# Chunked decaying attention: one of two decay products moves from VectorE to GpSimd

## What was changed

VectorE's product into `kt` is now GpSimd's, on the same operands. It waits for `b` of its chunk, for k, and for the products of the chunk before; TensorE waits for `kt_done` as well as `qt_done`, and SyncE waits for it before it loads over k. All of GpSimd's constants from `levels()` on stand behind its attention loop, ahead of the weight additions `add_1(0)`, `add_2(0)`; a semaphore `coarse_set` tells VectorE that those of the first search are there. ScalarE makes `f` of chunk n + 2 ahead of its copies of y and of the logits of chunk n - 1. The five products of the identity with itself ahead of `inside`, in two chunks of each batch, are gone.

```diff
@@ -39,7 +39,6 @@
     PARTS = P // (B * H)
     DE = D // PARTS
     PER_STEP = 5
-    FILL_EDGE = 5
     STORE_LAG = 5
 
 
@@ -337,6 +336,7 @@
         theta_spread = [sem("next_theta_spread"), sem("fine_theta_spread"), sem("first_theta_spread")]
         vec_round = [sem("next_vec_step"), sem("fine_vec_step")]
         levels_made = sem("levels_made")
+        coarse_set = sem("coarse_set")
         levels_set = sem("levels_set")
         floored_set = sem("floored_set")
         theta_set = sem("theta_set")
@@ -580,6 +580,7 @@
                     sp.wait_ge(f_done, n - SLOTS + 1)
                     load_z(n, s, D)
                     sp.wait_ge(qt_done, n - SLOTS + 1)
+                    sp.wait_ge(kt_done, n - SLOTS + 1)
                     load_qk(n, s, D)
                     if not first or c > SLOTS:
                         sp.wait_ge(y_done, n - SLOTS)
@@ -666,7 +667,6 @@
             def next_ends():
                 made(nc.gpsimd.tensor_scalar(starts_of[:], group[:], is_lev[:, 0:1], None, ALU.mult))
                 made(nc.gpsimd.tensor_scalar(theta[:, 1:2], is_lev[:, 0:1], NOT_FULL, None, ALU.mult))
-                nc.gpsimd.memset(floor_at[:, 0:1], -FLOOR).then_inc(levels_set, 1)
                 nc.gpsimd.memset(floor_at[:, 2:3], FLOOR).then_inc(levels_set, 1)
                 nc.gpsimd.memset(not_full[:], -NOT_FULL).then_inc(levels_set, 1)
 
@@ -690,6 +690,8 @@
                 for kind, width in enumerate((COARSE_WIDTH, WIDTH)):
                     starts = group[:].rearrange("p (e l) -> p e l", l=LEVELS)[:, :, 0]
                     made(nc.gpsimd.tensor_scalar(last_step[:, kind, :], starts, width[-1], None, ALU.mult))
+
+                nc.gpsimd.memset(floor_at[:, 0:1], -FLOOR).then_inc(coarse_set, 1)
 
             def levels():
                 pool.wait_ge(ready, 1)
@@ -710,25 +712,12 @@
                 if n % NC == 0 and n > 0:
                     pool.wait_ge(lowest_done, n // NC + 1)
                 nc.gpsimd.tensor_copy(total[:, n % NC], after[:, :, 0]).then_inc(total_kept, 1)
-                if n == 0:
-                    levels()
-                if n == 1:
-                    coarse_starts()
-                    coarse_steps()
-                if n > 1:
-                    pool.wait_ge(b_done, n + 1)
-                if n == 2:
-                    coarse_groups()
-                if n == 3:
-                    next_starts()
-                if n == 4:
-                    next_steps()
-                if n == 5:
-                    next_groups()
-                if n == 6:
-                    next_bits()
-                if n == 7:
-                    next_ends()
+                pool.wait_ge(b_done, n + 1)
+                s = n % NC % SLOTS
+                pool.wait_ge(qk_loaded[s], n // NC * (32 * NC // SLOTS) + 32 * (n % NC // SLOTS + 1))
+                if n > 0:
+                    pool.wait_ge(a_done, 2 * n)
+                nc.gpsimd.tensor_tensor(kt[:, n % 2, :, :], zqk[:, s, 2], after[:, :, 1:C + 1], ALU.mult).then_inc(kt_done, 1)
                 if n % NC:
                     b, c = n // NC, n % NC - 1
                     pool.wait_ge(u_copied, b * (NC - 1) + c + 1)
@@ -743,6 +732,16 @@
                     pool.wait_ge(total_kept, n + 1)
                     pool.wait_ge(y_done, b * NC + c)
                     nc.gpsimd.tensor_tensor(sdec[:, 1 - c % 2], state[:], total[:, n % NC, :, None].to_broadcast([P, NP, D]), ALU.mult).then_inc(sdec_done, 1)
+
+            levels()
+            coarse_starts()
+            coarse_steps()
+            coarse_groups()
+            next_starts()
+            next_steps()
+            next_groups()
+            next_bits()
+            next_ends()
 
             def add_1(e):
                 nc.gpsimd.dma_start(w_lo[:, 0:COL_W2], w12_dram[e, :, 0:COL_W2], accum_op=ALU.add, max_dma_last_dim=6144).then_inc(w1_lo, 16)
@@ -857,11 +856,11 @@
                         act.wait_ge(ks_turned, bi * (NC - 1) + c + 1)
                         nc.scalar.copy(ks[:].rearrange("p h d -> p (h d)"), pt).then_inc(ks_done, 1)
                     if older:
-                        y_over(bi if c > 0 else bi - 1, (c - 1) % NC, n - 1)
                         if splitting:
                             act.wait_ge(w_first_hi, n - PIECE_LAG + 1)
                         if ahead:
                             decay(bi + (c + 2) // NC, (c + 2) % NC)
+                        y_over(bi if c > 0 else bi - 1, (c - 1) % NC, n - 1)
                     if c < NC - 1:
                         act.wait_ge(u_done, bi * (NC - 1) + c + 1)
                         if older:
@@ -899,7 +898,7 @@
                         nc.scalar.activation(junk[:, 1, :], vt[1], ACT.Sign, bias=thr[:, k % 2:k % 2 + 1], scale=-1.0,
                                              accum_out=sgn[:]).then_inc(act_counted[kind], 1)
                     if kind == 2:
-                        act.wait_ge(levels_set, 3)
+                        act.wait_ge(levels_set, 2)
                         start_next(theta_spread[2], 1, 1)
                     expand(r + 1)
                 return body
@@ -1047,7 +1046,6 @@
                 dve.wait_ge(qk_loaded[c % SLOTS], bi * (32 * NC // SLOTS) + 32 * (c // SLOTS + 1))
                 dve.wait_ge(b_done, n + 1)
 
-                nc.vector.tensor_tensor(kt[:, c % 2, :, :], zqk[:, c % SLOTS, 2], after[:, :, 1:C + 1], ALU.mult).then_inc(kt_done, 1)
                 nc.vector.tensor_tensor(qt[:, c % 2, :, :], zqk[:, c % SLOTS, 1], b[:, :, 1:C + 1], ALU.mult).then_inc(qt_done, 1)
 
             def sum_logits(tiles, kept):
@@ -1094,7 +1092,7 @@
 
             dve.wait_ge(l_copied, 2)
             dve.wait_ge(y_done, NT)
-            dve.wait_ge(levels_set, 3)
+            dve.wait_ge(ready, 1)
 
             then(nc.vector.tensor_reduce(hi[:, 0:1], flat(L), AX.X, ALU.max))
             then(nc.vector.tensor_reduce(hi[:, 1:2], flat(L), AX.X, ALU.min))
@@ -1226,6 +1224,7 @@
                 prepare(r + 1)
                 assert steps[0] == FINE_STEPS, steps
 
+            dve.wait_ge(coarse_set, 1)
             a_round(2, COARSE, 1, 1)
             reject(1)
             before = steps[0]
@@ -1316,9 +1315,6 @@
             def inside(n, c, final=False):
 
                 out = py_last if final else py
-                if not final and c in (0, NC - 1):
-                    for i in range(FILL_EDGE):
-                        nc.tensor.matmul(pt[:, 0:P], ident[:], ident[:], start=True, stop=True)
                 pe.wait_ge(at_done, 2 * n + 2)
                 if not final and (not isinstance(n, int) or n >= 1):
                     pe.wait_ge(yT_copied, n)
@@ -1353,6 +1349,7 @@
                         if not (last and c == NC - 1):
                             earlier(n - 1, (c - 1) % NC, i)
 
+                    pe.wait_ge(kt_done, n + 1)
                     pe.wait_ge(qt_done, n + 1)
                     if older:
                         pe.wait_ge(at_done, 2 * n)
@@ -1467,7 +1464,7 @@
                 turn_v(r + 1)
 
             turn_v(1, False)
-            pe.wait_ge(levels_set, 3)
+            pe.wait_ge(levels_set, 2)
             searches(2, COARSE)(1, 1)
             rounds(pe, (next_search, searches(1, PASSES)))
             pe.wait_ge(ohh_tile_set, 1)
```

## The computation

```python
# attention: B, H, S, D = 4, 8, 768, 48
f = 1 / (1 + exp(-f_logit))
for t in range(S):
    state = f[:, :, t, :, None] * state + einsum('bhd,bhe->bhde', k[:, :, t], v[:, :, t])
    y[:, :, t] = einsum('bhd,bhde->bhe', q[:, :, t], state)
x = y.transpose(0, 2, 1, 3).reshape(3072, 384)
# experts: 8 of width 1024, at most 384 tokens each
logits = x @ w_gate        # (token, expert) pairs are taken from the largest logit down;
                           # a token goes to the first expert that has room
out[mask] = maximum(x[mask] @ w1[e], 0) @ w2[e]
# last: d_ff = 2048
h = out @ w_in
result = (h * cos(h)) @ w_out
```

## The kernel as it stood

| what | before |
|---|---|
| median of 3 runs | 838.42 us |
| profiled execution, its own time | 843.49 us |
| its span | 841.8 us |
| busy over the span: PE, DVE, ACT, POOL | 795.9, 483.2, 467.1, 117.1 us |
| 20 to 60 us: busy PE, DVE, ACT, POOL | 39.30, 38.92, 29.68, 17.26 us |
| 60 to 100 us: busy PE, DVE, ACT, POOL | 39.08, 39.48, 31.32, 8.40 us |
| last `at` of attention starts | 130.02 us |
| last token gather lands | 219.65 us |

### Its profile

One profiled execution on the slowest core, in us unless ns is written; L12 is line 12 of the kernel. 1 busy time (PEld: TensorE's weight loads), 2 busy tenths in 40 slices (PEclk: granted clock), 3 DMA queues, 4 the chain that ended last, 5 costly groups with the idle time before them and its releaser, 6 DMA issues.

```text
span 841.8 us, 15676 instructions
## 1 busy us (share of the span) xinstructions
PE 795.9 (95%) x5684; PEld 770.6 (92%) x5684; DVE 483.2 (57%) x974; ACT 467.1 (55%) x889; POOL 117.1 (14%) x200
## 2 busy tenths in 40 slices
PE   4999997786899999999999999999999999999995
PEld 4888886776899999999999999999999999999994
DVE  7999996767226625551763466156426725561662
ACT  3777774546438725941773386268428734942542
POOL 6521222000300020102012000201110120001001
PEclk9999998967899999999999999999999999999998
DMA  9898987910660714343272416144331814250000
GB/s 203 238 260 255 242 233 163 284 33 1 140 201 18 148 57 151 74 77 110 95 140 62 153 21 128 56 149 89 79 126 61 149 56 149 51 98 29 1 1 28
DMA packets 27801, 97.10 MB, mean 115 GB/s; under 512 B 4400, under 2 KB 10544, under 8 KB 25840
## 3 DMA queue, kind: packets, MB, share of 16 engines
q0 software_dynamic: 8480, 40.90, 23.0%
q1 hardware_dynamic: 19280, 55.66, 21.8%
HBM read 87.11 MB, written 9.44 MB: 115 GB/s over the span
## 4 chain that ended last, share of the span: by engine, by line
PE 76%; DVE 5%; issue 1%; ACT 1%; POOL 0%; DMA 0%; DVEq 0%; ACTq 0%; POOLq 0%
PE ps L1494 24%; PE ps L1496 24%; PE ps L1495 24%; PE ps L1417 3%; PE ps L1489 1%; DVE junk L1176 1%; DVE junk L1155 1%; DVE ohl L1250 0%; ACT junk L920 0%; DMA xg<-x_rows,idx 0%; DVE nth L1117 0%; PE ps L1313 0%; DVE Vx L1127 0%; POOL xg L765 0%; DVE at L1077 0%
## 5 line engine op out<-in xcount | busy, mean ns | idle before, releaser
L1494 PE MATMUL ps<-m_hi,w_hi 128*128 128x384 f32 x384 | 130.8, 341 | 0.2 <-DVE m_lo L1275 0.2
L1496 PE MATMUL ps<-w_hi,h_lo 128*128 128x384 f32 x384 | 129.7, 338 | 0.0
L1495 PE MATMUL ps<-w_lo,h_hi 128*128 128x384 f32 x384 | 129.3, 337 | 0.0
L1495 PE MATMUL ps<-m_lo,w_hi 128*128 128x384 f32 x384 | 129.1, 336 | 0.0
L1496 PE MATMUL ps<-m_hi,w_lo 128*128 128x384 f32 x384 | 129.0, 336 | 0.0
L1494 PE MATMUL ps<-w_hi,h_hi 128*128 128x384 f32 x384 | 128.9, 336 | 0.0
L1262 DVE SCALAR_TENSOR_TENSOR h_lo<-ps,h_hi 128x384 fp32r<-128x384 f32 x64 | 35.7, 558 | 152.0 <-ACT h_hi L946 152.0
L946 ACT ACTIVATE h_hi<-ps 128x384 fp32r<-128x384 f32 x64 | 31.5, 492 | 145.6 <-PE ps L1496 145.6
L1282 DVE TENSOR_TENSOR h_lo<-turn,h_hi 128x384 fp32r<-128x384 f32 x128 | 71.0, 555 | 57.6 <-ACT h_hi L969 57.6
L979 ACT ACTIVATE turn<-ps,quarter 128x384 f32<-128x384 f32 x128 | 73.8, 577 | 46.1 <-PE ps L1496 46.0
L973 ACT ACTIVATE turn<-turn 128x384 f32<-128x384 f32 x128 | 67.6, 528 | 42.6 <-DVE turn L1292 42.6
(11 more groups left out here) (241 smaller groups left out, 1539.4 us busy)
## 6 DMA issues: line engine op xcount, KB each, us to landing
w_lo<-in_w_dram POOLq DMA_DIRECT2D x16, 1536.0 KB, 11.0
w_raw<-in_w_dram SPq DMA_DIRECT2D x14, 1536.0 KB, 7.3
zqk<-in_zqk_dram SPq DMA_DIRECT2D x42, 192.0 KB, 3.7
w_raw<-in_wfirst_dram SPq DMA_DIRECT2D x24, 256.0 KB, 4.6
w_lo<-in_wfirst_dram POOLq DMA_DIRECT2D x2, 3072.0 KB, 25.9
vin<-in_vrow_dram SPq DMA_DIRECT2D x24, 192.0 KB, 4.2
x_rows<-y SPq DMA_DIRECT2D x24, 192.0 KB, 4.0
zqk<-in_zqk_dram SPq DMA_DIRECT2D x42, 96.0 KB, 3.8
```

The costliest lines, as they stand in the source:

```text
L1494: nc.tensor.matmul(out, w[0], x[0], start=first, stop=False)
L1495: nc.tensor.matmul(out, w[0], x[1], start=False, stop=False)
L1496: return nc.tensor.matmul(out, w[1], x[0], start=False, stop=last)
```

## Expected

It took VectorE to bound attention, with TensorE and the DMA close behind; 0.35 us less on each of some 22 chunks, about 8 us, with routing unchanged, gave 831 us, range 825 to 837.

## Timing with the edit

New time over old: 0.995, so faster.

The kernel now takes 834.85 us, the median of 20 runs (830.41 to 838.26); the kernel before took 837.99 us in 20 runs of the same series. The ratio is 0.995, with a 95% interval of 0.9934 to 0.9965: faster by 3 us by the medians and by 4 us by the ratio.

What follows compares the result with a forecast made beforehand.

Steps and rivals of the forecast that it cites:

- VectorE as the bound: In attention: VectorE sets the 5.10 us between `after` scans; without `kt`, 0.60 us, its period falls to about 4.5 us.
- A step of 4.75 us: In attention: the period from scan to scan becomes about 4.75 us, TensorE allowing 4.82 us in an inner chunk.
- DMA share of 0.98: In attention: DMA share rises from 0.91 to 0.98 and keeps the gain below the full 14 us.
- The identity products: In a batch's first and last attention chunks: fewer products, now without padding, average below TensorE's 4.82 us.
- `kt` hides on GpSimd: In attention: GpSimd's product takes at most 1.6 us and just hides behind about 1.9 us of VectorE work.
- The constants: After attention: GpSimd's constants start near 122 us, take about 20 us; coarse ones end near 134 us, before the `thr` copy.
- Routing keeps its length: After attention: routing is unchanged in length and the experts only move forward; later weight additions end long before the experts.
- slower case: In attention: GpSimd's product takes about 2.5 us, period about 5.2 us; late constants cost 2 us: about 843 us; slower 0.10.

## Review

### Why the prediction was right in its direction and wrong in some of its steps

**The main cause.** Attention became 10.6 us shorter (its last `after` scan starts at 112.98 and not 123.59 us), because VectorE, which set the pace, gave `kt` to GpSimd, and TensorE, which would have set it next, lost its padding, the products of the identity with itself. Part of that was lost again in routing, because GpSimd's constants stand ahead of the weight additions and push those over the first rounds: tried alone in the kernel before, this cost 2.5 us (841.3 against 838.77 us; 0.3 to 3.3 us by the interval). The changed kernel is faster by 3 to 4 us (834.85 against 837.99 us; ratio 0.995, 0.9934 to 0.9965). With the first two additions issued ahead of the constants and nothing else altered it took 828.24 us against 837.84 us of the kernel before in that series, a ratio of 0.9895.

**VectorE as the bound: right.** The prediction said that VectorE sets the pace of attention and that `kt` taken from it shortens the step. With `kt` back on VectorE and all else changed, the scans are 5.0 us apart again and the last starts at 123.06 us.

**A step of 4.75 us: too long.** The prediction put TensorE and the DMA as the next limits, at 4.75 us from scan to scan, and a gain of 8 us. The step is 4.43 us in most chunks, and attention gained 10.6 us. Two limits were set too tight. TensorE was given 4.82 us for an inner chunk, the old period less one wait; where it sets the pace its steps are 4.6 us (the scans of the kernel with identity products, and 105.25 to 109.86 us from one product of `kt` to the next in the changed kernel). Shorter steps at the turn of a batch make up for it (4.40 and 4.08 us from 63.94 us on). And the DMA share of 0.98 was taken as a brake; it reached 1.04 at 268 GB/s and nothing waited.

**The identity products: underrated.** The prediction named their absence only as an aside. With them back, `kt` on GpSimd saves 3.3 us of attention (last scan at 120.32 us) and the kernel takes 841.85 us, more than before. Without them but with `kt` on VectorE, attention gains 0.5 us in one profile and 1.8 us in another. Only the two together give 10.6 us, with the order of `f` on ScalarE, which no run tried alone. The figures of attention are good to some 1.7 us: the changed kernel's attention, with only work behind it altered, reached its last scan at 112.98 and at 114.72 us.

**`kt` hides on GpSimd: right, with one miss.** The prediction gave GpSimd's product at most 1.6 us, behind other work of VectorE. It took 1.18 us, and neither the scan nor TensorE waits for it in the chunk shown. What was missed is `lowest`, a small VectorE minimum of two SBUF operands that falls beside `kt` in two batches: 1.20 us in place of 0.15, a step of 5.82 and not 4.43 us. Moved behind `kt` it took 0.18 us. It was not waiting for `total`, its other source on GpSimd, which was done at 59.78 us, while `lowest` ran from 59.89 us on. The Trainium skill, SBUF — State Buffer, section "SBUF: two separate sides", says of VectorE and GpSimd that they share a pair of ports as "an **exclusive lock**, not a bandwidth split", taken also by a VectorE operation with two SBUF inputs against a GpSimd one that reads SBUF. The trace agrees: `lowest` ended 0.04 us after `kt`, and `at`, which reads PSUM, kept its 1.26 us beside `kt`.

**The constants: in time, as forecast.** The prediction had GpSimd's constants start near 122 us and take 20 us. They ran from 119.26 to 134.9 us, 16 us, and the coarse ones were there at 127.7 us, well before the `thr` copy at 135.83 us.

**"Routing keeps its length": the step that failed.** The prediction saw that the additions would start later and asked only whether they end before the experts need them. It priced late constants at 2 us in its slower case and at nothing in its own sum. What matters is what they run beside. With late additions each engine's read of the go-on value ahead of the second round takes 1.4 to 1.7 us and not 0.3 to 0.7 us, two in a row, and TensorE stands still for 2.3 to 2.5 us in place of 0.3. In three of the five profiles of such kernels a read ahead of the third round is long as well. Put into the kernel before by itself, this late start cost 2.5 us (841.3 against 838.77 us). Taken out of a kernel with `kt` on VectorE, it brought the ratio from 1.0027 to 0.9995; taken out of the changed kernel, from 0.995 to 0.9895, each time in another series. In the profile of late constants alone TensorE was granted half its clock, 1.2 in place of 2.4 GHz, right behind the hole (0.50 from 163 us on), where with early additions it kept 1.00 to 166 us; in the profile of the changed kernel it kept 1.00 too.

Lateness is not the only thing that differs. In all five profiles with long reads the three additions were issued within 1.8 us; in the three with short reads the third, of 3 MB, came 9 to 19 us after the second. Whether their place or their bunching lengthens the reads was not tried, and why a read slows at all stays open. Traffic alone does not do it: with early additions the reads were short at a DMA share above 1.0 and 206 to 221 GB/s as well.

So a size too small in attention and a missed loss in routing partly cancelled, and that 831 us lay close to 834.85 us is in part luck.

**What stays open.** From 0.995 and 0.9895 of 838 us the late additions would cost the changed kernel 4.6 us, but those two ratios come from different series. With `lowest` moved and the additions left late the kernel took 830.82 us (ratio 0.9915) in the series of the 828.24 us, and that is no clear difference. Against the 10.6 us of attention stand 3 to 4 us in all. A loss of 0.3 to 4.6 us in routing leaves 2 to 7 us that no run explains.

Part of it may lie in TensorE's clock. At an equal mean clock the changed kernel gains more: 834.0 to 836.3 us against 842.4 to 843.9 us for the kernel before at 0.972, and 830.7 and 832.3 against 837.1 to 839.1 us at 0.978, so 6 to 8 us at the middle of each group. But it was granted 0.977 or more in only 4 of 20 executions, the kernel before in 28 of 41 in two later series (its clocks beside the changed kernel are not on record). Over all runs, kernels with late additions had 0.977 or more in 19 of 57 executions, those with early ones in 40 of 58. That fits the profiles in which the clock fell behind the longer hole. That the late additions cause it is not shown.

### What to carry to other kernels

When work leaves the engine that sets the pace, look at once at what padding and small operations the next engine carries: it may have hidden them only behind the first. When an engine gets a block of work ahead of a transfer that it issues, ask not only whether the transfer still lands in time but beside which stage it now runs, above all one where the engines wait for single small reads. VectorE operations on two SBUF operands are best kept out of the time of a GpSimd operation, the small ones too, since 0.15 us can become 1.2 us.

### What was not expected of the hardware

- A read of one value from SBUF into a register took 0.28 to 0.32 us without DMA traffic, 0.31 to 0.67 us under the additions of the kernel before, and 1.4 to 1.7 us under late ones, on ScalarE, VectorE and TensorE alike; it was so ahead of the second round in all five profiles with late additions and in none of the three with early ones.
- In four of those five profiles the clock granted to TensorE fell to about 0.5 right behind the hole of 2.4 to 2.5 us; in the fifth, with a hole of 2.3 us, it did not.
- GpSimd's copy of 4 elements a partition took 1.13 us where VectorE's scan of two SBUF operands had started before it, and 0.19 us where the copy started first.
- The 16 DMA engines carried 268 GB/s at a busy share of 1.04 in attention without holding anything up.
